# Queries and keys handed over head dimension by token; their turning on TensorE replaced by work on ScalarE and GpSimd

## The diff under test

The host hands over `q` and `k` with head dimension ahead of token, and both heads of a pair are loaded as one tile of 128 partitions by 576 tokens, by one transfer for queries and one for keys, in three buffers each. TensorE's transposes of queries and keys are gone, and so are ScalarE's copies of them out of PSUM. ScalarE rounds from SBUF into the high part. In the first two pairs it scales while it rounds, and VectorE makes the low part. In the other pairs GpSimd first scales the raw queries in place, all 576 columns, then ScalarE rounds, and GpSimd makes the low part from SBUF. ScalarE's rounding in step 1 of a pair moves behind its exponential. The expert stages are not touched.

```diff
--- before.py
+++ after.py
@@ -19,7 +19,7 @@
     AX = mybir.AxisListType
     ds = bass.ds
 
-    B, H, S, DH = q.shape
+    B, H, DH, S = q.shape
     E, D, F = w1.shape
     N = B * S
     P = 128
@@ -68,7 +68,7 @@
 
 
-    QUICK, WHOLES = 2, 3
+    QUICK, RAWS = 2, 3
 
     def qk_parts(pair, n):
 
@@ -177,16 +177,8 @@
         def sba(name, shape):
             return attention.enter_context(nc.sbuf_tensor(name, shape, fp32))
 
-        def every_sixth(a, part):
-
-            half = part // 2
-            return a.rearrange("d (p j) -> d j p", j=XJ)[:, half * (XJ // 2):(half + 1) * (XJ // 2), :]
-
-        def blocks(a):
-            return a.rearrange("d (j p) -> d j p", p=XP)
-
-        qn = [sba(f"qn{i}", [XP, XJ, 2, DH]) for i in range(2)]
-        kn = [sba(f"kn{i}", [XP, XJ, 2, DH]) for i in range(2)]
+        qn = [sba(f"qn{i}", [P, S]) for i in range(RAWS)]
+        kn = [sba(f"kn{i}", [P, S]) for i in range(RAWS)]
         vn = [sba(f"vn{i}", [P, 2, NI, DH]) for i in range(2)]
 
...
@@ -235,14 +224,15 @@
-        q_loaded = [sem(f"q_loaded{i}") for i in range(2)]
-        k_loaded = [sem(f"k_loaded{i}") for i in range(2)]
+        q_loaded = [sem(f"q_loaded{i}") for i in range(RAWS)]
+        k_loaded = [sem(f"k_loaded{i}") for i in range(RAWS)]
+        q_begun, k_begun = sem("q_begun"), sem("k_begun")
-        qk_transposed, qk_copied = sem("qk_transposed"), sem("qk_copied")
-        qk_rounded, qk_split, qlast_copied = sem("qk_rounded"), sem("qk_split"), sem("qlast_copied")
+        q_scaled, qk_rounded, qlast_copied = sem("q_scaled"), sem("qk_rounded"), sem("qlast_copied")
+        quick_split, qk_split = sem("quick_split"), sem("qk_split")
@@ -315,15 +305,19 @@
                           ).then_inc(w2_loaded[slot], 16)
 
+        def heads_of(a, pair):
+            b, u = pair // NPAIR, pair % NPAIR
+            return a[b, 2 * u:2 * u + 2, :, :].rearrange("h d s -> (h d) s")
+
+        def split_of(pair, parts):
+
+            return (quick_split, 4 * pair + parts) if pair < QUICK else (qk_split, 4 * (pair - QUICK) + parts)
+
         @block.sync
         def _(sp):
-            def load_qk(pair, of=((q, qn, q_loaded), (k, kn, k_loaded))):
-                b, u, par = pair // NPAIR, pair % NPAIR, pair % 2
-                for h in range(2):
-                    for src, dst, done in of:
-                        rows_of = src[b, 2 * u + h, :, :]
-                        rows_of = rows_of.rearrange("(j p) d -> p j d", p=XP) if pair < QUICK else rows_of.rearrange("(p j) d -> p j d", p=XP)
-                        sp.dma_start(dst[par][:, :, h, :], rows_of).then_inc(done[par], 16)
+            def load_qk(pair):
+                for src, dst, done in ((q, qn, q_loaded), (k, kn, k_loaded)):
+                    sp.dma_start(dst[pair % RAWS][:, :], heads_of(src, pair)).then_inc(done[pair % RAWS], 16)
 
             def load_v(pair):
                 b, u, par = pair // NPAIR, pair % NPAIR, pair % 2
@@ -353,7 +347,8 @@
                 if phase:
                     sp.sem_inc(released, 16 * FIRSTS)
 
-            load_qk(0, ((q, qn, q_loaded),))
+            sp.dma_start(qn[0][:, 0:S // 2], heads_of(q, 0)[:, 0:S // 2]).then_inc(q_begun, 16)
+            sp.dma_start(qn[0][:, S // 2:S], heads_of(q, 0)[:, S // 2:S]).then_inc(q_loaded[0], 16)
             load_v(0)
             sp.dma_start(wg1[:, :, :], w_gate.rearrange("(c p) e -> p c e", p=P)).then_inc(wg1_loaded, 16)
             sp.dma_start(cap64[:, :], bass.AP(tensor=capacity.tensor, offset=0, ap=[[0, P], [1, 1]])
@@ -362,14 +357,15 @@
             sp.dma_start(wg2[:, :, 0:E], w_gate2.rearrange("(c p) e -> p c e", p=P)).then_inc(consts_loaded, 16)
             sp.dma_start(wg2[:, :, E:E + 1], w_skip.rearrange("(c p o) -> p c o", p=P, o=1),
                          allow_slow_non_contiguous=True).then_inc(consts_loaded, 16)
+            load_qk(2)
 
             CLEAR_PAIRS = [4, 8, 12, 13]
             for pair in range(PAIRS):
                 b, u = pair // NPAIR, pair % NPAIR
 
-                if pair + 2 < PAIRS:
-                    sp.wait_ge(qk_transposed, 4 * (pair + 1))
-                    load_qk(pair + 2)
+                if pair + RAWS < PAIRS:
+                    sp.wait_ge(*split_of(pair, 4))
+                    load_qk(pair + RAWS)
 
                 if pair + 1 < PAIRS:
                     if pair:
@@ -484,7 +480,7 @@
             def copy_qlast(pair):
                 par = pair % 2
 
-                pool.wait_ge(qk_split, 4 * pair + 3)
+                pool.wait_ge(*split_of(pair, 3))
                 for to, of in ((qlast_hi, qT_hi), (qlast_lo, qT_lo)):
                     for hh in range(2):
                         own = slice(hh * DH, (hh + 1) * DH)
@@ -493,11 +489,18 @@
 
                 pool.wait_ge(qlast_copied, pair + 1)
 
+            def scale_q(pair):
+                raw = qn[pair % RAWS]
+                pool.wait_ge(q_loaded[pair % RAWS], 16 * (pair // RAWS + 1))
+                g.tensor_scalar(raw[:, :], raw[:, :], SCALE, None, ALU.mult).then_inc(q_scaled, 1)
+
+                pool.wait_ge(q_scaled, pair - QUICK + 1)
+
             def split_qk(pair, part):
-                par, i = pair % 2, 4 * pair + part
-                hi, lo = [every_sixth(a[par][:, :], part) for a in ((qT_hi, qT_lo), (kT_hi, kT_lo))[part % 2]]
-                pool.wait_ge(qk_rounded, i + 1 - 4 * QUICK)
-                g.tensor_tensor(lo.bitcast(f32r), blocks(whole[i % WHOLES][:, :]), hi, ALU.subtract).then_inc(qk_split, 1)
+                cols = slice(part // 2 * (S // 2), (part // 2 + 1) * (S // 2))
+                hi, lo = [a[pair % 2][:, cols] for a in ((qT_hi, qT_lo), (kT_hi, kT_lo))[part % 2]]
+                pool.wait_ge(qk_rounded, 4 * pair + part + 1)
+                g.tensor_tensor(lo.bitcast(f32r), (qn, kn)[part % 2][pair % RAWS][:, cols], hi, ALU.subtract).then_inc(qk_split, 1)
 
             copy_qlast(0)
             link(g.memset(wgx[:, :, :, :], 0.0))
@@ -565,6 +568,7 @@
                 if pair < QUICK:
                     copy_qlast(pair)
                 else:
+                    scale_q(pair)
                     for part in range(4):
                         split_qk(pair, part)
                         b = pair // NPAIR - 1
@@ -828,14 +832,14 @@
             def split_qk(pair, part):
                 par, i = pair % 2, 4 * pair + part
                 cols = slice(part // 2 * (S // 2), (part // 2 + 1) * (S // 2))
-                src = qkp if pair else first_qkp[part]
-                dve.wait_ge(qk_copied, i + 1)
+                src = (qn, kn)[part % 2][pair % RAWS][:, cols]
+                dve.wait_ge(qk_rounded, i + 1)
                 if part % 2 == 0:
                     last = vec.scalar_tensor_tensor(out=qT_lo[par][:, cols].bitcast(f32r), in0=src, scalar=SCALE,
                                                     in1=qT_hi[par][:, cols], op0=ALU.mult, op1=ALU.subtract)
                 else:
                     last = vec.tensor_tensor(kT_lo[par][:, cols].bitcast(f32r), src, kT_hi[par][:, cols], ALU.subtract)
-                last.then_inc(qk_split, 1)
+                last.then_inc(quick_split, 1)
 
             def step_copy(g):
                 full = WIDTH[g % STEPS] // P * P
@@ -1206,25 +1210,21 @@
         def _(act):
             sc = nc.scalar
 
-            def copy_qk(pair, part):
+            def round_qk(pair, part):
 
                 which, half, par = part % 2, part // 2, pair % 2
                 cols = slice(half * (S // 2), (half + 1) * (S // 2))
-                src = qkp if pair else first_qkp[part]
-                i = 4 * pair + part
-                act.wait_ge(qk_transposed, i + 1)
-                hi = (qT_hi, kT_hi)[which][par][:, cols].bitcast(f32r)
-                if pair >= QUICK and i - WHOLES >= 4 * QUICK:
-                    act.wait_ge(qk_split, i - WHOLES + 1)
-                to = hi if pair < QUICK else whole[i % WHOLES][:, :]
-                if which == 0:
-                    sc.activation(to, src, ACT.Copy, scale=SCALE).then_inc(qk_copied, 1)
+                if pair == 0 and half == 0:
+                    act.wait_ge((q_begun, k_begun)[which], 16)
+                elif pair < QUICK or which:
+                    act.wait_ge((q_loaded, k_loaded)[which][pair % RAWS], 16 * (pair // RAWS + 1))
                 else:
-                    sc.activation(to, src, ACT.Copy).then_inc(qk_copied, 1)
-                if pair >= QUICK:
-                    act.wait_ge(qk_copied, i + 1)
-                    hi = every_sixth((qT_hi, kT_hi)[which][par][:, :], part).bitcast(f32r)
-                    sc.activation(hi, blocks(whole[i % WHOLES][:, :]), ACT.Copy).then_inc(qk_rounded, 1)
+                    act.wait_ge(q_scaled, pair - QUICK + 1)
+                if pair >= QUICK and part == 0:
+
+                    act.wait_ge(scores_ready, STEPS * (pair - 1))
```

(50 more changed lines are left out.)

## What the kernel has to compute

```python
scores = scale * np.matmul(q, k.transpose(0, 1, 3, 2))       # scale = 1/sqrt(64)
mask = (pos[:, None] // 64) >= (pos[None, :] // 64)
scores = np.where(mask, scores, -1000000000.0)
...
attn = attn / (np.sum(attn, axis=-1, keepdims=True) + 1e-09)
x = np.matmul(attn, v)                                       # then (B * S, H * D) = (2304, 512)
...
h = np.maximum(np.einsum('ecd,edf->ecf', disp, w1), 0.0)     # first experts, w1 (8, 512, 1024), capacity 576
y = np.einsum('ecf,efd->ecd', h, w2)
out[i] = gate_w[i] * y[expert_idx[i], pos[i]]
...
h = np.maximum(xc[mask] @ w1[e], 0.0)                        # second experts, where x @ w_skip > 0
y[mask] = gate_w[mask, None] * (h @ w2[e])
out[do_compute] = xc + y
```

## Baseline

| | |
|---|---|
| time before, median of 3 runs | 678.19 us (677.2 to 678.28) |
| span of the profiled execution | 678.2 us |
| TensorE matmul busy | 661.2 us, 97% |
| TensorE weight load busy | 579.9 us, 86% |
| VectorE busy | 371.2 us, 55% |
| ScalarE busy | 299.8 us, 44% |
| GpSimd busy | 204.9 us, 30% |
| granted TensorE clock, 0 to 300 us | 1.00 |

### Profiler output for the unedited kernel

How to read it: one execution, slowest core, us unless ns; L and a number is a source line. 1 busy time by engine, 2 the same in 40 slices (tenths; PEclk the granted TensorE clock), 3 DMA queues, 4 the chain that set the end, 5 groups by cost and what they waited for, 6 DMA issues and landing times.

```text
span 678.2 us, 17096 instructions
## 1 busy us (share of the span) xinstructions
PE 661.2 (97%) x5584; PEld 579.9 (86%) x5585; DVE 371.2 (55%) x1029; ACT 299.8 (44%) x713; POOL 204.9 (30%) x329
## 2 busy tenths in 40 slices
PE   7999999999998999999999999999999999999997
PEld 6788788788787889898899888888899999899996
DVE  2777887887887743367633367434721453411144
ACT  3777888778785122244422244113222352311233
POOL 5643336336343212322232212222122131112112
PEclk9999999999999999999999999999999999999999
DMA  8766667746733249510721148882365779701101
GB/s 172 177 179 151 188 162 220 185 105 175 167 99 109 67 120 314 180 35 24 248 68 33 47 165 310 315 315 80 121 233 173 276 281 308 266 31 49 44 18 34
DMA packets 95615, 105.89 MB, mean 156 GB/s; under 512 B 63757, under 2 KB 63757, under 8 KB 95568
## 3 DMA queue, kind: packets, MB, share of 16 engines
q1 hardware_dynamic: 84608, 81.03, 39.5%
q0 software_dynamic: 8912, 22.36, 10.2%
q10 hardware_dynamic: 2048, 1.87, 1.0%
HBM read 83.44 MB, written 28.63 MB: 165 GB/s over the span
## 4 chain that ended last, share of the span: by engine, by line
PE 91%; DVE 5%; issue 1%; ACT 1%; DMA 1%; POOL 0%; another core or an unknown queue 0%; DVEq 0%; POOLq 0%; ACTq 0%
PE ps L1577 33%; PE ps L1585 25%; PE ps L1472 7%; PE ps L1423 6%; PE ps L1447 5%; PE ps L1399 4%; PE ps L1479 3%; PE ps L1549 2%; PE ps L1413 2%; PE ps L1555 1%; DVE negmax L824 1%; DMA queue<-xs,idxq 1%; PE ps L1563 1%; PE ps L1440 1%; PE ps L1390 1%
## 5 line engine op out<-in xcount | busy, mean ns | idle before, releaser
L1577 PE MATMUL ps<-xT,w 128*128 128x128 f32 x1344 | 159.4, 276 | 1.2 <-issue 1.0
L1577 PEld LDWEIGHTS ps<-xT,w 128*128 128x128 f32 x1344 | 155.1, 192 | 5.0 <-issue 3.0
L1585 PE MATMUL ps<-w_hi,hT_hi 128*128 128x512 f32 x256 | 104.7, 409 | 0.5 <-DVE hT_lo L1093 0.3
L1585 PE MATMUL ps<-w_lo,hT_hi 128*128 128x512 f32 x256 | 100.3, 392 | 0.0
L1585 PE MATMUL ps<-w_hi,hT_lo 128*128 128x512 f32 x256 | 99.7, 389 | 0.0
L1304 ACT ACTIVATE hT_hi<-ps 128x512 fp32r<-128x512 f32 x64 | 38.0, 593 | 115.8 <-PE ps L1577 115.8
L1577 PE MATMUL ps<-xT,w_last 128*128 128x128 f32 x704 | 86.3, 277 | 0.3 <-issue 0.3
L1577 PEld LDWEIGHTS ps<-xT,w_last 128*128 128x128 f32 x704 | 82.3, 192 | 3.3 <-issue 2.5
L1093 DVE SCALAR_TENSOR_TENSOR hT_lo<-ps,hT_hi 128x512 fp32r<-128x512 f32 x64 | 44.2, 691 | 63.4 <-ACT hT_hi L1304 60.3
L1299 ACT ACTIVATE w_hi<-w2all 128x1024 fp32r (+1 forms) x48 | 47.0, 1046 | 62.5 <-PE ps L1585 51.4
L545 POOL DMA_INDIRECT out<-xs,idxo x32 | 37.4, 1168 | 110.2 <-DVE xs L1126 102.7
(11 more groups left out here) (198 smaller groups left out, 1030.5 us busy)
## 6 DMA issues: line engine op xcount, KB each, us to landing
w2all<-in_moe_w SPq DMA_DIRECT2D x10, 2048.0 KB, 15.0
w<-in_moe_w SPq DMA_DIRECT2D x7, 2048.0 KB, 8.8
rows<-queue POOLq DMA_DIRECT2D x36, 257.0 KB, 3.0
w2all<-in_moe_w SPq DMA_DIRECT2D x16, 512.0 KB, 4.9
w<-in_moe_w SPq DMA_DIRECT2D x12, 512.0 KB, 4.1
w_last<-in_moe_w SPq DMA_DIRECT2D x3, 2048.0 KB
qn<-in_q SPq DMA_DIRECT2D x32, 144.0 KB, 5.0
out<-pad SPq DMA_DIRECT2D x4, 1152.0 KB, 7.3
```

What stands on the lines that cost most here:

```text
L1577: last = mm(hTp[j // 4][:, j % 4, :], w1s[slot][:, c, j * P:(j + 1) * P], xT[:, c, :], start=(c == 0), stop=(c == DC - 1))
L1585: last = mm(yp, h_[:, j, :].bitcast(f32r), w_[:, j, :].bitcast(f32r), start=(j + n == 0), stop=(j == FC - 1 and n == 2))
```

## A guess before measuring

The prediction took TensorE to set attention's pace (59.29 of 60 us busy). Gains of 23 (transposes) and 1 (start), less 4 (VectorE) and 3 (late scaling), made 17 us less: 661 us, range 653 to 670.

## On the chip

New time over old: 1.0018, so close to no change.

The kernel after takes 679.54 us (median of 20 runs, 676.82 to 680.96), the kernel before 678.21 us in as many (676.26 to 680.20). The ratio is 1.0018, 95% interval 1.0010 to 1.0026: slower by 1.3 us (0.2%), where 17 us less was forecast. The profiled execution has a span of 677.7 us.

A forecast was written before the change was run, and what follows sets the result against it.

The forecast's parts named there:

- the price of the late scaling: GpSimd's scaling behind a waiting scatter, first pairs of the last two batches: ScalarE waits, 1.5 us each, 3 us lost.
- The gain from the transposes: TensorE in attention: 64 groups of three transposes removed, worth 19.8 to 31 us, taken as 23 us.
- the start: Start of the kernel: no transposes before the first scores, about 1 us gained.
- what VectorE takes back: Attention: with pairs at 11.4 us VectorE is 90% busy, its waits reach TensorE; 4 us lost over 16 pairs.
- The strongest way to the other side: GpSimd's scaling late for every pair: ScalarE stalls about 1.7 us in 14 pairs, 24 us, about 680 us; slower 0.04.

## Afterwards

### Why the prediction was wrong

The main cause of the outcome: the scaling of the queries on GpSimd came late for three pairs, ScalarE stood still for 13.2 us in these three waits, TensorE behind it for 10.7 us, and TensorE's clock fell as well. With the scaling on ScalarE, everything else as in the kernel after, the kernel took 663.88 us instead of 679.54, a ratio to the kernel before of 0.9786 instead of 1.0018. So the stops cost 15.7 us, and that is all that the change had won (14.6 us) and a little more. With the scaling left on GpSimd and only moved forward in its order, in the three places, 665.59 us (ratio 0.9815) came out: it is the place of the scaling that cost, not its length.

**The step that failed: the price of the late scaling (3 us forecast, about 16 measured).** The prediction said that twice the scaling stands behind a scatter which waits for its index, that ScalarE would wait some 2.4 us, and that slack would leave 1.5 us of each. That happened, at the two places named; three things in the term were wrong.

- *One stop was left out, the longest.* The first scaling stands behind GpSimd's making of constants and eight stores of padding rows and ran at 25.55 us. ScalarE waited 6.0 us for it, and TensorE stood still 4.4 us. With that scaling alone moved ahead of the stores the kernel took 672.4 us (ratio 0.9911). The timeline of the kernel before showed what GpSimd has to do at the start; the sum looked at the loop alone.
- *The wait was longer and there was hardly any slack.* The sum took the times of the kernel before, where ScalarE was done with its exponential 0.54 us ahead of the scatter's end (0.45 with the reading of the sum that follows it). In the kernel after it was done 1.96 us ahead (98.70 and 100.66 us), and 1.71 us at the other place: the copy out of PSUM is gone and the rounding has moved behind, and these had stood ahead of the exponential. The waits were 3.72 and 3.47 us, and TensorE, which needs the copy of the turned probabilities that stands behind ScalarE's wait, stood still 3.28 and 3.03 us of them. The scaling took 1.65 us where 1.9 had been estimated, so it was not the length of the scaling. With the two scalings moved ahead of the scatter the kernel took 669.78 us (ratio 0.9880).
- *The clock was left out.* In its profile the kernel before was granted 1.00 in all of attention. After, the clock stood at 0.74 from 30 to 40 us and at 0.67 from 100 to 110 us, behind and in TensorE's holes. Filling the holes with dummy transposes, with ScalarE's three long waits as they were, kept the clock at 1.00 there and took 4.3 us off (ratio 0.9955 against 1.0018); the three slow pairs were 6.4 us shorter. The Trainium skill, TensorE: Matmul & The Clock Gate, section What's actually happening, has it that the throttled state is the default and that activity releases it. The second half fits the trace: behind the first hole the clock is 0.50 from 30 to 34 us, with TensorE busy all the time, and 1.00 from 36 us on; the first half no run here shows.

TensorE's 10.7 us of standing still and the 4.3 to 6.4 us of the clock make 15 to 17 us, which fits the 15.7 measured.

**The gain from the transposes, the start, and what VectorE takes back (20 us forecast, 14.6 measured).** The prediction took 23 us for the 64 groups, 4 us back for VectorE's pace, and 1 us from the start. With the scaling on ScalarE and the stops gone the kernel was 14.6 us faster than the kernel before. For an ordinary pair the parts were measured:

| what | a pair, us | difference |
|---|---|---|
| before | 12.84 | |
| scaling on ScalarE; dummy transposes in the old places, ScalarE not waiting for them | 12.48 | 0.36 less |
| without them, VectorE's copies on ScalarE | 11.53 | 0.95 less |
| without them, VectorE's copies left | 11.88 | 0.35 given back |

Sixteen such pairs would make 21 us gross and 6 back, near the 23 and 4. But the gross figure has two sources where the prediction argued from one. The larger is TensorE's own time, 0.24 us a group, where the prediction read 0.31 from the start times and took 0.36. The smaller is a chain: ScalarE waited for TensorE's group (34 us in all in the kernel before) and the exponentials stood behind that wait. Dummies alone put back only 0.96% of the time; dummies for which ScalarE waits and which it copies out, with the rounding ahead of the exponential again, put back all of it (ratio 0.9995), though queries and keys came in the new layout. How much of that is the wait and how much the place of the rounding was not taken apart. As much work on ScalarE without the wait made an ordinary pair no longer (12.49 us) and the whole kernel only 0.26%. And not all pairs are ordinary: where VectorE has the router of a batch to do and keeps its copies, the pair was 12.9 us long with or without the dummies.

**What was right.** Attention was paced by TensorE, the expert stages behind it kept their work and moved with it (460.9 us from the last pair's maximum to the end before, 461.3 after), the start gained (TensorE's first transposes gone; VectorE's first maximum of that kind at 19.11 us instead of 20.75), and the danger lay in GpSimd's scaling. The strongest way to the other side had been named as a scaling late for every pair, at 680 us (its own terms, 678 - 20 + 24, give 682); that time came out (679.54 us) by chance, from three long stops and the clock and not from 14 short ones.

### What to carry to other kernels

When work moves to an engine that runs in its own order, lay out what stands ahead of it in that order, at the start of the program as well as in the loop, and ask when the consumer will be there after the change, not before it. Do not count on slack when engines wait for each other in a ring, though they run a step or two ahead: here 10.7 us of ScalarE's 13.2 us of waits reached TensorE. Where TensorE stands still for several us, a lower clock behind it can come on top (here 4.3 us of the whole kernel on three stops). After a step is taken off the engine that sets the pace, look at the next one: here moving 63 small copies from VectorE to ScalarE made another 0.7%, and the best kernel, 657.3 us (ratio 0.9716), is the change with the scaling and those copies on ScalarE.

### What the runs showed of the hardware

GpSimd's scaling in place of 128 by 576 fp32, one input, took 1654 ns at the median in the kernel after, 2.9 ns a column. Its subtraction of 288 columns, two inputs, took 959 ns in the kernel before, where one input and the output had a stride of six columns, and 797 ns, 2.8 ns a column, in the kernel after, where all lay side by side. So here one input cost as much a column as two. The Trainium skill, GPSIMD Engine Reference, section 4.1 Engine selection, calls one-input work "roughly line-rate"; by the two numbers here it is no quicker than work on two inputs, which the same line calls about twice as slow as VectorE's.

ScalarE's rounding of 288 columns took 0.44 us in the kernel after, and 0.738 us in the kernel before, where it was written with a stride of six columns.

Behind its three stops of 3.0 to 4.4 us in the kernel after, TensorE's clock was at the lower of its two levels (1.2 instead of 2.4 GHz) for some us: the granted clock was 0.50 from 30 to 34 us and from 104 to 110 us. But the length of the stop did not decide it alone. With the first scaling moved ahead of the stores, the stop of 3.02 us near 150 us left the clock at 1.00, and that pair took 14.82 us instead of 16.28. With the scaling moved forward and VectorE's copies on ScalarE, a stop of only 2.24 us near 106 us was followed by a clock of 0.50 from 108 to 110 us.
